# The channel network in the order of ranks, and unused TensorE products in the routing

### What is the reference?

```python
def _attn_ref(q, k, v, tau):                      # 4 x 8 heads, 576 tokens, 64 channels
    scores = scale * np.matmul(q, k.transpose(0, 1, 3, 2))
    thresh = np.max(scores, axis=-1, keepdims=True) - tau
    scores = np.where(scores >= thresh, scores, -1000000000.0)
    attn = softmax(scores)
    return np.matmul(attn, v)

def _moe_ref(x, w_gate, w_local, w1, w2):         # 8 experts, 512 -> 1024 -> 512
    for b in range(B):
        prev_e = -1
        for s in range(S):
            fresh_e = int(np.argmax(logits[b, s]))
            if s == 0 or local_gate[b, s] < 0.5:
                e = fresh_e
            else:
                e = prev_e if prev_e >= 0 else fresh_e
            prev_e = e
            h = np.maximum(x[b, s] @ w1[e], 0.0)
            out[b, s] = p[e] * (h @ w2[e])

def _moe2_ref(x, g_ln, w_ch1, w_ch2):             # 512 -> 2048 -> 512
    xn = (x - mu) / np.sqrt(var + 1e-06) * g_ln
    ch = np.maximum(xn @ w_ch1, 0.0) @ w_ch2
    return x + ch
```

### Which lines change?

There are two parts. The first gives the channel network another order: its blocks now take the tokens by rank, the place in the sorted list without the gaps between experts. Each token gets a card of 16 bytes (place, gate, token number), which GpSimd scatters to DRAM by rank with 20 indirect DMAs, and which SyncE reads back. A block of 384 ranks then lies in a known range of sorted rows, the first one in the first ten tiles, so its gather is issued before the last experts are done, and its normalisation and transposes are placed inside the last three steps of the expert loop. The outputs are scattered to their tokens by indirect DMAs of GpSimd instead of SyncE's plain stores. The load of the third expert's weights moves ahead of part of the ring's stores. The split of the second channel weight moves into the first block. The second part adds products without a use on TensorE, into a bank that nobody reads at that time, at five places of the routing. Buffers are laid out anew for both; that part of the diff is left out.

```diff
+        FIRST_TILES = ((TB * P - 1) + (E - 1) * (P - 1)) // P + 1
...
-            sp.wait_ge(s_pos, 1)
-            pv4 = pos_i[:, :, :].rearrange("p (b j) o -> p b j o", j=NJ)
-            pd = pos_dram.rearrange("(b s) o -> b s o", b=B)
-            for b in range(B):
-                sp.dma_start(pd[b, 0:BODY, :].rearrange("(j p) o -> p j o", p=P), pv4[:, b, 0:NJ - 1, :]).then_inc(s_posd, 16)
-                sp.dma_start(pd[b, BODY:S, :], pv4[0:TAIL, b, NJ - 1, :]).then_inc(s_posd, 16)
-
             def keep_rows(t):
                 r, use = (t - 2) % RING, (t - 2) // RING
                 sp.wait_ge(s_rg[r], 16 * (use + 1))
@@ -428,12 +437,15 @@
 
             for t in range(2, 2 + RING):
                 keep_rows(t)
-            sp.wait_ge(s_posd, 32 * B)
-            for o in range(2):
-                sp.dma_start(pos_t[:, o, :], pos_dram.rearrange("(t p) o -> p t o", p=P)[:, :, o]).then_inc(s_post, 16)
+            for half in range(2):
+                sp.wait_ge(w_sp[half], 2)
+                load_expert(2, half)
             for t in range(2 + RING, MT):
                 keep_rows(t)
-            with sp.Fori(2, E) as e:
+            sp.wait_ge(s_card, 16 * TT)
+            for o in range(3):
+                sp.dma_start(by_rank[:, o, :], rank_dram.rearrange("(t p) o -> p t o", p=P)[:, :, o]).then_inc(s_post, 16)
+            with sp.Fori(3, E) as e:
...
-            def store(b, par):
-                for j in range(TB):
-                    sp.wait_ge(c_o, b * TB + j + 1)
-                    sp.dma_start(out_r[bass.ds(b * (TB * P) + j * P, P), :], xm[:, par, j, :]).then_inc(c_st[par], 16)
-            with sp.Fori(0, NB // 2) as g:
-                store(g * 2, 0)
-                store(g * 2 + 1, 1)
...
+            pool.wait_ge(s_rank, 1)
+            for t in range(TT):
+                rows = P if t % NJ < NJ - 1 else TAIL
+                pool.indirect_dma_start(rank_dram, bass.IndirectOffsetOnAxis(rank_i[0:rows, t:t + 1].bitcast(U32), 0),
+                                        card[0:rows, t, :], None).then_inc(s_card, 16)
...
-            split_later(E, 0)
-
-
-            pool.wait_ge(m_st[0], 16 * (MT // 2 + 1))
-            pool.wait_ge(m_st[1], 16 * (MT // 2))
-            pool.wait_ge(s_post, 32)
 
             def gather(b):
                 for j in range(TB):
                     t = b * TB + j
-                    pool.indirect_dma_start(xm[:, b % 2, j, :], None, ys_dram,
-                                            bass.IndirectOffsetOnAxis(pos_t[:, 0, t:t + 1].bitcast(U32), 0)
-                                            ).then_inc(c_g[b % 2] if b else c_g0[j], 16)
-
+                    pool.indirect_dma_start(xm[b % 2][:, j, :], None, ys_dram if b else ys_dram[0:FIRST_TILES * P, :],
+                                            bass.IndirectOffsetOnAxis(by_rank[:, 0, t:t + 1].bitcast(U32), 0)
+                                            ).then_inc(c_g[b % 2], 16)
+
+            pool.wait_ge(s_post, 48)
+            for r in range(RING):
+                pool.wait_ge(s_rs[r], 16 * len(range(2 + r, MT, RING)))
+            for par in range(2):
+                pool.wait_ge(m_st[par], 16 * len(range(par, FIRST_TILES, 2)))
             gather(0)
+            split_later(E, 0)
+            pool.wait_ge(m_st[0], 16 * (MT // 2 + 1))
+            pool.wait_ge(m_st[1], 16 * (MT // 2))
             gather(1)
             for b in range(NB):
-                if b >= 2:
-                    pool.wait_ge(c_st[b % 2], (b // 2) * 16 * TB)
-                    gather(b)
+                for j in range(TB):
+                    t = b * TB + j
+                    pool.wait_ge(c_o, t + 1)
+                    pool.indirect_dma_start(out_r, bass.IndirectOffsetOnAxis(by_rank[:, 2, t:t + 1].bitcast(U32), 0),
+                                            xm[b % 2][:, j, :], None).then_inc(c_st[b % 2], 16)
+                if b + 2 < NB:
+                    pool.wait_ge(c_st[b % 2], (b // 2 + 1) * 16 * TB)
+                    gather(b + 2)
...
+            def idle_products(count):
+
+                for _ in range(count):
+                    pe.matmul(scores[:, 1, 1, :], ident_r[:, :], w_hl[:, 0, 0, 0:BANK], start=True, stop=True)
+
+            idle_products(8)
             pe.wait_ge(s_code, 1)
             for j in range(NJ):
                 mm = pe.transpose(scores[0:B, 0, :, :].rearrange("p a c -> p (a c)")[:, j * P:(j + 1) * P],
                                   code[:, :].rearrange("p (b j) -> p b j", j=NJ)[:, :, j], ident[:, :])
             mm.then_inc(s_ct, 1)
+            idle_products(5)
             pe.wait_ge(s_last, 1)
             for j in range(NJ):
                 mm = pe.transpose(scores[:, 1, 0, j * B:(j + 1) * B], codeT[:, j * P:(j + 1) * P], ident[0:B, 0:B])
             mm.then_inc(s_lt, 1)
 
+            idle_products(3)
             pe.wait_ge(s_oh, 1)
             by_expert = onehot[:, :, :].rearrange("p t e -> p e t")
             pe.matmul(ptr[:, 0, 0:E * TT], ones[:, :], by_expert, start=True, stop=True)
             pe.matmul(ptr[:, 1, 0:E * TT], before[:, :], by_expert, start=True, stop=True).then_inc(s_cnt, 1)
 
+            idle_products(18)
             for t in range(TT):
...
+            def transposed_at(b, slot, j):
+
+                t = b * TB + j
+                pe.wait_ge(c_xn, t + 1)
+                ge(pe, c_xth, t if isinstance(b, int) and b == 0 else t - 1)
+                ge(pe, c_xtl, t if isinstance(b, int) and b == 0 else t - 1)
+                for c in range(KC):
+                    mm = pe.transpose(ptr[:, slot, c * P:(c + 1) * P], xn[slot][:, c * P:(c + 1) * P], ident[:, :])
+                mm.then_inc(c_tp, 1)
+
             def expert_tile(t, par, has_tile, has_prev, more):
                 if has_tile:
                     first_product(t, par)
                 if more:
                     rows_transposed(t + 1, 1 - par)
+                elif has_tile:
+                    transposed_at(0, 0, 0)
+                else:
+                    transposed_at(0, 0, 2)
                 if has_prev:
                     second_product(t - 1)
+                if has_tile and not more:
+                    transposed_at(0, 0, 1)
                 if has_tile:
                     hidden_transposed(t)
 
+            idle_products(24)
             pe.wait_ge(s_plan, 1)
             rows_transposed(0, 0)
             tiles(pe, expert_tile)
...
-            pe.wait_ge(m_y, MT)
-            for j in range(TB):
-                transposed_at(0, j % 2, j)
...
+            each = counted3[:, :, TT - 1]
+            link(dve.tensor_tensor_scan(rank_end[:, :], one[:, 0:1].broadcast_to([P, E]), each, 0.0, ALU.mult, ALU.add))
+            link(dve.tensor_tensor(skipped[:, :], base[:, :], rank_end[:, :], ALU.subtract))
+            link(dve.tensor_tensor(skipped[:, :], skipped[:, :], each, ALU.add))
+            link(dve.tensor_tensor(t8[:, :, :], onehot[:, :, :], skipped[:, :].unsqueeze(1).broadcast_to([P, TT, E]), ALU.mult))
+            link(dve.tensor_reduce(code[:, :], t8[:, :, :], AX.X, ALU.add))
+            dve.tensor_tensor(rank_i[:, :], best[:, :], code[:, :], ALU.subtract).then_inc(s_rank, 1)
+            dve.wait_ge(s_rank, 1)
+            dve.memset(mv[0:1, 0, 0:1], 0.0).then_inc(s_plan, 1)
...
+                ending = isinstance(t, int) and t == MT - 2
+                if ending:
+                    dve.wait_ge(s_post, 48)
+                    dve.tensor_tensor(prob2[:, :], by_rank[:, 1, :].bitcast(F32), by_rank[:, 1, :].bitcast(F32),
+                                      ALU.mult).then_inc(c_p2, 1)
+                    dve.wait_ge(c_p2, 1)
+                    moments(0, 0)
                 if has_tile:
                     dve.wait_ge(m_h, t * 2 + 3)
                     dve.tensor_scalar(h_sb[:, BANK:FE], scores[:, 0, 1, :], 0.0, None, ALU.max).then_inc(m_relu[1], 1)
                 if more:
                     take_rows(t + 1, 1 - par)
+                elif has_tile:
+                    take_normalised(0, 0, 0)
+                    normalise(0, 1, 0, 0)
+                else:
+                    take_normalised(0, 2, 0)
                 if has_prev:
                     dve.wait_ge(m_done, t + 1)
                     ge(dve, m_st[1 - par], ((t - 1) // 2) * 16)
                     dve.tensor_copy(y_sb[:, 1 - par, :], ptr[:, 1, :]).then_inc(m_y, 1)
+                if has_tile and not more:
+                    take_normalised(0, 1, 0)
+                    normalise(0, 2, 0, 0)
                 if has_tile:
                     for half in range(2):
                         dve.wait_ge(m_hth, t * 2 + 1 + half)
@@ -1307,6 +1404,9 @@
                                           hidden_banks[half].rearrange("p (c q) -> p c q", q=P),
                                           hT[:, 0, half * 4:half * 4 + 4, :].bitcast(F32),
                                           ALU.subtract).then_inc(m_htl, 1)
+                if ending:
```

(168 more changed lines are left out.)

62 lines of the change are left out of this document (7 added, 55 removed).

### Where does the old version spend its time?

How to read it: one execution, slowest core, us unless ns; L and a number is a source line. 1 busy time by engine, 2 the same in 40 slices (tenths; PEclk the granted TensorE clock), 3 DMA queues, 4 the chain that set the end, 5 groups by cost and what they waited for, 6 DMA issues and landing times.

```text
span 1190.9 us, 20510 instructions
## 1 busy us (share of the span) xinstructions
PE 1119.0 (94%) x6836; PEld 1006.8 (85%) x6837; DVE 518.9 (44%) x1151; ACT 416.5 (35%) x821; POOL 369.3 (31%) x313
## 2 busy tenths in 40 slices
PE   4999999999999839999999899599999999999998
PEld 4999999999999828888888688498998989899897
DVE  5777777777777542222222222262221403122120
ACT  4767777677776611112111111231110202111010
POOL 1222222200000048399999998100000000000000
PEclk9999999999999959999999899889999999999999
DMA  8222232223223246934455423400101001010000
GB/s 230 57 56 50 67 72 59 50 50 73 66 59 116 76 117 187 349 124 177 176 180 190 176 106 110 138 1 10 45 1 39 15 18 35 9 44 9 18 1 26
DMA packets 110145, 100.66 MB, mean 85 GB/s; under 512 B 69856, under 2 KB 79072, under 8 KB 109600
## 3 DMA queue, kind: packets, MB, share of 16 engines
q1 hardware_dynamic: 98560, 76.06, 20.9%
q0 software_dynamic: 3440, 11.27, 3.4%
q10 hardware_dynamic: 8112, 12.88, 3.2%
HBM read 73.44 MB, written 22.04 MB: 80 GB/s over the span
## 4 chain that ended last, share of the span: by engine, by line
PE 81%; issue 5%; POOL 4%; ACT 3%; DVE 2%; DMA 1%; POOLq 0%; DVEq 0%
PE pvo L648 12%; PE scores L865 6%; PE scores L866 6%; PE scores L867 6%; PE ptr L635 5%; PE scores L625 3%; PE scores L795 3%; PE scores L796 3%; PE scores L797 3%; POOL w_hl L537 3%; PE scores L626 3%; PE pvo L796 3%; PE bankx L795 3%; PE pvo L795 3%; PE bankx L797 3%
## 5 line engine op out<-in xcount | busy, mean ns | idle before, releaser
L648 PE MATMUL pvo<-v_raw,pT 128*128 128x64 f32 (+1 forms) x1440 | 183.7, 275 | 8.6 <-ACT x_pair L941 7.8
L648 PEld LDWEIGHTS pvo<-v_raw,pT 128*128 128x128 f32 x1440 | 171.8, 191 | 22.0 <-issue 20.3
L1114 DVE SCALAR_TENSOR_TENSOR p_sb<-scores,thr,e_sb 128x576 f32<-128x576 f32 x144 | 117.8, 818 | 75.0 <-ACT e_sb L916 72.7
L1073 ACT ACTIVATE hTc<-scores 128x384 fp32r<-128x384 f32 x96 | 47.2, 492 | 262.9 <-PE scores L867 262.9
L865 PE MATMUL scores<-xnT,w_hl 128*128 128x384 f32 x384 | 129.2, 336 | 1.5 <-DVE xnT L1358 1.5
L477 POOL TENSOR_TENSOR thr<-neg_tau,negm 128x1 f32<-128x1 f32 x144 | 27.3, 190 | 331.4 <-DVE negm L1105 331.4
L866 PE MATMUL scores<-xnT,w_hl 128*128 128x384 f32 x384 | 129.0, 336 | 0.0
L867 PE MATMUL scores<-xnT,w_hl 128*128 128x384 f32 x384 | 128.9, 336 | 0.0
L916 ACT ACTIVATE e_sb<-scores,negm 128x576 f32<-128x576 f32 x144 | 106.9, 743 | 56.3 <-DVE negm L1105 53.6
L540 POOL TENSOR_TENSOR w_hl<-w_raw,w_hl 128x4096 fp32r<-128x4096 f32 x14 | 126.2, 9015 | 1.1
L921 ACT COPY pT<-ptr 128x640 f32<-128x640 f32 x144 | 99.6, 692 | 59.4 <-PE ptr L635 58.6
(11 more groups left out here) (202 smaller groups left out, 2102.6 us busy)
## 6 DMA issues: line engine op xcount, KB each, us to landing
w_raw<-in_moe_w SPq DMA_DIRECT2D x16, 2048.0 KB, 8.7
w_raw<-in_moe_w_ch SPq DMA_DIRECT2D x4, 2048.0 KB, 8.9
y_sorted<-y_sb ACTq DMA_DIRECT2D x25, 256.0 KB, 2.1
x_sorted<-ring SPq DMA_DIRECT2D x23, 256.0 KB, 4.7
xg<-x_sorted ACTq DMA_DIRECT2D x23, 256.0 KB, 2.9
q1T<-q1T SPq DMA_DIRECT2D x32, 144.0 KB, 2.4
out<-xm SPq DMA_DIRECT2D x18, 256.0 KB, 2.0
q_raw<-in_q SPq DMA_DIRECT2D x32, 128.0 KB, 2.4
```

The source lines that it names most:

```text
L648: mm = pe.matmul(pvo[:, 0:width], pT[:, (par + i) % 2, c, :], v_raw[:, par, c, heads, :].rearrange("p h d -> p (h d)"), start=(c == 0), st ...
L1114: dve.scalar_tensor_tensor(p_sb[:, i % 3, 0:S].rearrange("p (a c) -> p a c", **two), scores[:, (par + i) % 2, :, 0:HALF], thr[:, m:m + 1], ...
```

### How long did it take before?

| | |
|---|---|
| median of 3 runs | 1194.56 us (1193.23 to 1194.91) |
| the profiled execution's own time | 1192.66 us |
| its span in the profile | 1190.9 us |
| TensorE busy | 1119.0 us (94% of the span) |
| mean granted TensorE clock | 0.976 |
| GpSimd busy | 369.3 us (31%) |
| chain that ended last: TensorE, GpSimd | 81%, 4% |
| store of one output tile, issue to landing | 2.0 us median |

### Faster or slower?

New time over old: 1.0061, so slower.

The changed kernel takes 1201.17 us (median of 4 runs, 1200.18 to 1203.2) against 1194.74 us before: ratio 1.0061, 95% interval 1.0046 to 1.0076. It is slower by 6.4 us in the medians. The profiled execution has a span of 1198.2 us, 7.3 us more than before.

The account below looks back on a forecast made before the run. The prediction took GpSimd's gapless weight splits to bound the expert stretch, and TensorE's gap to cost time at the channel network's passage. Terms -16.5 + 11 + 1 = -4.5 us gave 1190.0 us, range 1179 to 1196 us.

Parts of the forecast that it names:

- The passage to the channel network closes, -16.5 us: Between last expert and first channel product: 16.9 us and 1.7 us of half clock go, 1.6 and 0.5 us given back.
- The half clock at the start of the channel network: First 3.5 us of channel products ran at half clock, 0.32 us each; full clock there was to save 1.7 us.
- The work moved into the last expert tiles costs 1.6 us: In the last expert tiles: later hidden values and the transposes give back 1.6 us of the gain at the passage.
- The weight splits start about 11 us later, and TensorE waits for them: In the experts: 20 scatters take some 25 us, gathers slip about 2, splits start at 509.5, last expert 11 us later.
- The unused products save some 3 us that count for nothing, because TensorE then waits longer for GpSimd: In the routing: clock back before the rows arrive saves some 3 us, but TensorE waits longer for GpSimd, so nothing counted.
- The end costs 1 us: At the end: an indirect store, 3.41 us by a gather's time, replaces one of 2.0 us, issue unchanged: 1 us more.
- Nothing else changes: Whole kernel: the sum has terms only for the passage, the last expert's delay and the final store.

### Why was the prediction wrong?

The forecast was 1190.0 us, 4.5 us faster; measured was 1201.17 us against 1194.74, 6.4 us slower (7.3 us by the spans of the two profiles). The main cause of the measured outcome is that the change loads GpSimd in three ways, and pays for each. Its 20 small scatters take 25.0 us ahead of the weight splits, so that the splits begin 13.5 us later and the last expert tile 13.2 us later even where nothing else holds it up (754.27 us against 741.04). Its running splits hold up two tiny VectorE products, which costs 8.8 us in the last expert tiles. Its final drain, which closes its program, adds 7.5 us at the end. Against these 29.5 us stand 15.6 us won at the passage to the channel network and 6.7 us within that network, of which 5.4 are a side effect of the new buffer layout and the rest goes with the half clock at its start. But for rounding, this leaves the 7.3 us between the two spans.

- *The passage to the channel network closes, -16.5 us.* Right in mechanism, and near in size where nothing disturbs it. In a run in which the two held-up VectorE products took one operand from PSUM, and so were no longer held up, 21.1 us lie between the last tile's first product and the first channel product (754.27 to 775.33 us); before it was 36.6 us (741.04 to 777.67). That is 15.6 us less. The half clock at the start of the channel network, put at 1.7 us, goes too: its first products are 0.17 us apart instead of 0.32.
- *The work moved into the last expert tiles costs 1.6 us.* This step failed. The estimate has no term for what GpSimd does beside this work. GpSimd was splitting weights, and two VectorE products with both operands in SBUF waited for its instructions to end: 5.00 and 6.70 us for 18 and 3 elements. TensorE waited 4.2 us for the hidden values behind them and went on at half clock (0.43 us a product instead of 0.23). Against the run with one operand in PSUM, that is 5.4 us until the last tile starts and 3.4 us within it, 8.8 us. In that run they took 0.18 and 0.16 us and the kernel 1192.25 us instead of 1201.17. The Trainium skill says so too: "SBUF — State Buffer", section "Who interferes with whom", has a VectorE instruction with two SBUF inputs contend with a GpSimd instruction that reads SBUF. This case's trace agrees: the two products end at 748.66 and 757.66 us, within 0.03 us of GpSimd's own.
- *The weight splits start about 11 us later, and TensorE waits for them.* Right in mechanism, too small in size: 13.5 us for the splits and 13.3 for the last expert (690.67 us against 677.33). The scatters took 25.0 us, 1.25 us each, as estimated from gathers of 2 KB rows, although they carry 16 bytes a row. The row gathers before them ended 4 us later instead of 2; GpSimd waited up to 7.4 us for a store of its ring of buffers, before up to 2.6, and these stores came behind the early weight load in SyncE's order. With the scatters left out and the cards made up, the kernel took 1177.51 us, some 24 us less: the last expert started 19.6 us earlier, at 671.05 us, and the drain at the end was 1.6 us shorter.
- *The unused products save some 3 us that count for nothing, because TensorE then waits longer for GpSimd.* Right that nothing counts; the 3 us were not there to be saved. Without the unused products the second expert tile started at 447.70 us, with them at 448.46, before the change at 451.72. What came earlier is the first gather of rows, which landed at 434.84 us instead of 438.33. The clock fell to half after a sparse stretch behind the first 34 unused products, 13 of the last 24 ran at half clock, and they held TensorE up to 438.29 us. With the scatters left out as well, the last expert started at 671.05 us with the unused products and at 671.50 without.
- *The end costs 1 us.* This step failed. The estimate looked at the scatter alone, which landed in 2.7 us. What follows it was not looked at: GpSimd's drain, 6.68 us, which before ran from 1055.5 us beside TensorE's work. With the last tile stored by SyncE the drain started at 1177.4 us, hidden again, and the kernel took 1193.33 us.
- *Nothing else changes.* The forecast has no term for the channel network's second products, which came 2.7% closer together by the new layout. Moving three small buffers in the kernel before, and nothing else, gives 1187.65 us against 1193.51. This helped the changed kernel, so without it the forecast would have been further off.

The runs do not show what the drain waits for, nor which distance between two buffers makes a product 6 ns longer; one other layout was tried. A kernel with all three of GpSimd's costs taken away was not run, so that they add up is a reading of the traces.

### What carries over to other kernels?

Before work is moved into a stretch, look at what the other engines do there: a VectorE product with two SBUF operands that takes 0.2 us beside an idle GpSimd lasts until GpSimd's running split ends beside a busy one (5.00 and 6.70 us here), and one operand in PSUM avoids it. Let a GpSimd program that issues indirect DMAs end early, and give the last store to another engine, so that its drain (5.05 and 6.68 us where nothing ran beside it) is hidden. Count small indirect DMAs by their number, not their bytes, when GpSimd's work is what other engines wait for.

### What did the runs show of the hardware that was not expected?

- GpSimd's drain at the end of the block took 6.68 us behind a scatter that had landed, and 5.05 us in the kernel without the 20 card scatters, so it is not one fixed time: 81 indirect DMAs in the first program and 61 in the second make an estimate of 0.08 us for each, though the two also write their output rows in another order. The 8.00 us before and the 7.81 us with the last tile stored by SyncE include the run of the last gathers or of the last scatter.
- An indirect DMA of 128 rows takes GpSimd 0.97 us at 16 bytes a row and 0.95 us at 2 KB, and 0.3 us of issue either way; 64 rows take 0.91.
- fp32r products of 512 columns started every 233.4 ns or every 227.1 ns by where their stationary operand lay in SBUF, in the two layouts tried, with 27 elements a partition between them.
- A VectorE normalisation from SBUF to SBUF is held too: in the run with one operand in PSUM the first took 2.12 us from 756.33 us, while GpSimd's split ran to 758.16, and 0.54 us once the splits were over.
- The first gather of rows landed in 7.13 us before and in 3.47 us in the run without unused products, where eight small stores of the position list are no longer issued ahead of it; that the stores were the reason was not tried by itself.
